# Loops over the batches written out, with all waits on constants

### What is the reference?

```python
# attention: q, k, v, f_logit are (4, 8, 768, 48)
f = 1 / (1 + exp(-f_logit))
for t in range(S):
    state = f[:, :, t, :, None] * state + einsum('bhd,bhe->bhde', k[:, :, t], v[:, :, t])
    y[:, :, t] = einsum('bhd,bhde->bhe', q[:, :, t], state)
# first layer: x is (4, 768, 384), rank 32
u = x + (x.T @ U @ V).T
x = u + relu(u @ w_ch1) @ w_ch2
# second layer
theta = x @ w_theta
y = w_tok_r @ (x * cos(theta)) + w_tok_i @ (x * sin(theta))
u = x + y
out = u + relu(u @ w_ch)
```

### What was edited?

Every `Fori` over the batches becomes a Python loop, so the bodies are written out three times for each engine and the batch number is a Python number. Every wait and address in them becomes a constant. The test that told "batch 0" from "a register" becomes the helper `later`. The fallback path behind `If(g_flag > 0)` keeps its loops; it isn't taken with these inputs.

```diff
+def later(batch):
+
+    return not isinstance(batch, int) or batch > 0
...
-                if c == 2 and not isinstance(a, int):
+                if c == 2 and later(a):
                     sp.wait_ge(pe_y, C * a)
-                elif c >= 3 or not isinstance(a, int):
+                elif c >= 3 or later(a):
...
-            with sp.Fori(0, B - 1) as b:
+            for b in range(B - 1):
                 for c in range(C):
                     load_chunk(b + 1, c)
...
-            with pool.Fori(0, B - 1) as b:
+            for b in range(B - 1):
                 second_pool(b, second(False))
...
-            with pe.Fori(0, B - 1) as b:
+            for b in range(B - 1):
                 for ahead, step in iteration(True):
                     if step[0] in ATTENTION_KINDS:
                         attention(b + 1, step)
                     elif step in R_INDEX:
                         lead(b + ahead, step)
                     else:
                         mix_mlp(b, step)
...
-            with pe.Fori(0, B - 1) as b:
+            for b in range(B - 1):
                 for step in second(False):
                     second_pe(b, step, 1)
```

More of the change, by code:

```diff
@@ L442, in load_x2 @@
                 rows = slice(k * P, (k + 1) * P)
-                if not isinstance(b, int):
+                if later(b):
                     sp.wait_ge(pool_z, C * b - C + k + 1)
@@ L536, in _ @@
             first(0)
-            with pool.Fori(1, B) as b:
+            for b in range(1, B):
                 first(b)
@@ L579, in attention @@
                     act.wait_ge(pe_r, r_done(a, "f", c))
-                    if c >= 2 or not isinstance(a, int):
+                    if c >= 2 or later(a):
                         act.wait_ge(dve_r, r_done(a, "k", c - 2))
@@ L586, in attention @@
                     act.wait_ge(dve_g, C * a + c + 1)
-                    if c >= 3 or not isinstance(a, int):
+                    if c >= 3 or later(a):
                         act.wait_ge(dve_s, NST * a + max(c - 2, 0))
@@ L598, in attention @@
                     act.wait_ge(pe_y, C * a + c + 1)
-                    if not isinstance(a, int):
+                    if later(a):
                         act.wait_ge(dve_r, r_done(a, "v", c - C))
@@ L695, in _ @@
             act.wait_ge(pool_w, 6)
-            with act.Fori(0, B - 1) as b:
+            for b in range(B - 1):
                 for ahead, step in iteration(True):
@@ L941, in _ @@
                 lead(0, step)
-            with dve.Fori(0, B - 1) as b:
+            for b in range(B - 1):
                 for ahead, step in iteration(True):
@@ L983, in attention @@
                 kind, c = step
-                begun = not isinstance(a, int) or a > 0
+                begun = later(a)
                 slot, n = c % 2, C * a + c
```

### What did one profiled run look like?

How to read it: one execution, slowest core, us unless ns; L and a number is a source line. 1 busy time by engine, 2 the same in 40 slices (tenths; PEclk the granted TensorE clock), 3 DMA queues, 4 the chain that set the end, 5 groups by cost and what they waited for, 6 DMA issues and landing times.

```text
span 781.0 us, 14751 instructions
## 1 busy us (share of the span) xinstructions
PE 728.9 (93%) x5625; PEld 695.1 (89%) x5625; DVE 400.2 (51%) x767; ACT 290.0 (37%) x469; POOL 125.8 (16%) x99
## 2 busy tenths in 40 slices
PE   3567699999999999999999999997999999999998
PEld 2335599999999999999999999996999999999998
DVE  3578456474256564265664341365446356346315
ACT  5555145443044452064361130336233223333311
POOL 1554000000000000000000000006443442341430
PEclk9868989999999999999999999999999999999999
DMA  9996405241005341014400063003003202202101
GB/s 166 219 260 113 81 14 91 52 92 33 21 22 92 63 81 32 24 38 73 81 12 2 31 224 140 1 21 126 28 11 112 61 10 88 73 20 67 55 1 60
DMA packets 123734, 54.48 MB, mean 70 GB/s; under 512 B 104000, under 2 KB 121664, under 8 KB 123680
## 3 DMA queue, kind: packets, MB, share of 16 engines
q1 hardware_dynamic: 120224, 48.97, 28.6%
q10 hardware_dynamic: 3456, 4.72, 1.8%
HBM read 44.24 MB, written 9.44 MB: 69 GB/s over the span
## 4 chain that ended last, share of the span: by engine, by line
PE 84%; DMA 6%; DVE 3%; ACT 3%; issue 2%; SPq 1%; POOLq 0%; DVEq 0%; ACTq 0%
PE bank L978 22%; PE bank L980 21%; PE bank L979 21%; DMA gate_raw<-in_f_logit_dram 6%; PE bank L1022 3%; PE bank L1046 2%; PE bank L1005 2%; PE bank L1143 2%; PE bank L1068 2%; PE bank L1040 2%; ACT gate_exp L672 1%; PE bank L1077 1%; PE bank L1055 1%; PE bank L1015 1%; PE bank L996 1%
## 5 line engine op out<-in xcount | busy, mean ns | idle before, releaser
L548 POOL TENSOR_TENSOR zf<-xa,sincos 128x384 f32<-128x384 f32 x48 | 49.3, 1048 | 570.3 <-PE bank L980 461.4
L978 PE MATMUL bank<-uth,w1h 128*128 128x384 f32 x288 | 101.7, 353 | 2.6 <-DVE utl L810 1.2
L978 PE MATMUL bank<-w2h,hh 128*128 128x384 f32 x288 | 101.4, 352 | 0.0
L978 PE MATMUL bank<-zh,wth 128*128 128x384 f32 x288 | 99.7, 346 | 0.0
L980 PE MATMUL bank<-uth,w1l 128*128 128x384 f32 x288 | 97.6, 339 | 0.0
L979 PE MATMUL bank<-utl,w1h 128*128 128x384 f32 x288 | 97.4, 338 | 0.0
L980 PE MATMUL bank<-zh,wtl 128*128 128x384 f32 x288 | 96.9, 336 | 0.0
L979 PE MATMUL bank<-zl,wth 128*128 128x384 f32 x288 | 96.7, 336 | 0.0
L980 PE MATMUL bank<-w2h,hl 128*128 128x384 f32 x288 | 96.6, 335 | 0.0
L979 PE MATMUL bank<-w2l,hh 128*128 128x384 f32 x288 | 96.4, 335 | 0.0
L619 ACT ACTIVATE hh<-bank 128x384 fp32r<-128x384 f32 x96 | 46.9, 488 | 128.7 <-PE bank L980 128.6
(11 more groups left out here) (119 smaller groups left out, 1315.3 us busy)
## 6 DMA issues: line engine op xcount, KB each, us to landing
f_in<-in_f_logit_dram SPq DMA_DIRECT2D x24, 192.0 KB, 4.2
q_in<-in_q_dram SPq DMA_DIRECT2D x24, 192.0 KB, 3.2
k_in<-in_k_dram SPq DMA_DIRECT2D x24, 192.0 KB, 3.9
v_in<-in_v_dram SPq DMA_DIRECT2D x24, 192.0 KB, 4.3
gate_raw<-in_f_logit_dram SPq DMA_DIRECT2D x4, 1152.0 KB, 11.3
w_raw<-in_moe_w_ch_dram SPq DMA_DIRECT2D x6, 768.0 KB, 6.7
x_spill<-x_out ACTq DMA_DIRECT2D x24, 192.0 KB, 2.0
xa<-x_spill SPq DMA_DIRECT2D x24, 192.0 KB, 3.1
```

Source lines behind the costliest of these rows:

```text
L548: ins = pool.tensor_tensor(zf[:, k % 2, i, :], xa[:, k % C, :], sincos[k % 2][:, i, :], ALU.mult)
L978: pe.matmul(out_ap, wh, xh, start=start, stop=False)
```

### What were the times without the change?

| | |
|---|---|
| measured time | 786.05 us (783.94 to 786.39) |
| time of the profiled execution | 782.62 us |
| its span in the trace | 781.0 us, 14751 instructions |
| PE busy | 728.9 us, 93%, 5625 matmuls |
| DVE busy | 400.2 us, 51% |
| ACT busy | 290.0 us, 37% |
| POOL busy | 125.8 us, 16% |
| PE busy in 200 to 300 us and 300 to 400 us | 98.74 us and 99.20 us of 100 |
| PE busy in 600 to 700 us | 100.00 us of 100 |
| share of PE in the chain that ended last | 84% |

### Did it help?

New time over old: 0.9948, so faster.

The kernel with the loops written out takes 780.96 us, the median of 7 runs (779.64 to 782.31), against 786.05 us for the kernel before (783.14 to 788.94 in the 7 runs that stand beside them). The ratio is 0.9948 with a 95% interval of 0.9926 to 0.9969, so 0.52% or 4.1 us less (0.0052 x 786.05), with an interval of 2.4 to 5.8 us.

The account below looks back on a forecast made before the run. The prediction took TensorE to bound both loops. It added 1.72 us at the first loop's jumps and 0.3 us for register waits to 2.0 us, so 786.05 - 2.0 = 784.0 us, with a range of 781.5 to 786.6 us.

Parts of the forecast that it names:

- the jumps of the first loop: At TensorE's two jumps back in the first loop, gaps of 1.09 and 0.63 us above the pitch go, 1.72 us together.
- nothing to gain at the second loop's jumps: At the second loop's jump, matmul starts are 0.18 us apart, the ordinary pitch, so no time is saved there.
- TensorE's waits on registers: In the first loop, they cost TensorE hardly more than waits on constants; 0.3 us was added for them.
- 33 places: Places in the first loop where TensorE waits on registers, at perhaps 0.01 to 0.04 us more each.
- cheaper register arithmetic on the other engines changes nothing that the end sees: In both loops, loads, VectorE and ScalarE end in time, so cheaper register arithmetic on them gains nothing at the end.
- the sum of idle time: In stretches of the first loop, TensorE is busy over 98% of the time, idle about one microsecond per iteration.
- within 0.3%: Outcome class for the whole kernel: time changes by no more than 0.3% either way, chance 0.51.
- the one that had 0.39: Outcome class for the whole kernel: faster by over 0.3%, chance 0.39.

### Why the gain was twice as large as forecast

**The outcome and its cause.** Writing out the loops made the kernel 0.52% faster (0.26% to 0.74%), 4.1 us. It comes from the first loop alone: with the first loop alone written out the ratio was 0.9947, with the second alone 1.0002. Measured between the starts of the same two of TensorE's matmuls, the stretch of the first loop took 412.86 us before and 408.26 us after. Two unrelated costs go from it, of about the same size. One is TensorE's stall at its two jumps back: with TensorE alone written out the stretch was 2.18 us shorter, of which 1.92 us at the jumps. The other is ScalarE's table loads (of the function tables for logarithm and exponential) that began too late: with all loops kept and only the order of two waits of ScalarE swapped, the same stretch was 2.39 us shorter. The two add to 4.57 us, and the whole change took 4.60 us from it. The stretch of the second loop gives 0.86 us back, for 3.7 us in all.

**Right: the jumps of the first loop.** The prediction read their price from the distance of matmul starts, 1.09 and 0.63 us above the pitch, 1.72 us together. Both seams fell to 0.17 us. The matmul after each jump also came 0.10 us late, which the prediction left out, so the jumps were worth 1.92 us against this trace. The price is not fixed: in three other kernels that kept TensorE's first loop the two distances added up to 1.76, 1.79 and 2.05 us, against 2.06 us here.

**Right: nothing to gain at the second loop's jumps.** Starts at that seam were 0.18 us apart before and are 0.18 us apart now.

**Right: TensorE's waits on registers cost it nearly nothing.** The prediction gave them 0.3 us, the low end of its own 33 places at 0.01 to 0.04 us. With TensorE alone written out, 0.26 us are left when the jumps are taken away. That the size fits is luck: 0.24 us of it fall at one place per batch, ahead of the transposes of `kd` (VectorE's scaled keys), and at the other places nothing was seen.

**Wrong: "cheaper register arithmetic on the other engines changes nothing that the end sees".** This is the step that failed. The prediction went by the sum of idle time, about one microsecond per iteration, and took VectorE and ScalarE to end in time. It put the gain from those engines at nothing. With all engines but TensorE written out the stretch of the first loop was 2.89 us shorter, 0.30 us of it at jumps that happened to be cheaper in that trace, so some 2.6 us. The signs were in the profile before: TensorE waited 1.0 us in three waits for VectorE's `kd`, and its starts there were 0.66 to 0.67 us apart in place of 0.17 us. The chain to kd goes from VectorE's scans over ScalarE's table load of 1.28 us and a logarithm, a second table load and an exponential, back to VectorE. The words "register arithmetic" also missed what the registers do. They moved a wait. Where a register instruction stands between two waits, to work out the value of the second, it carries the wait written first, and the engine's own instruction the one written last. With two constant waits the engine's instruction carries the one written first, and the other stands on an instruction ahead. So with registers the table load of each batch's first logarithm stood behind the scans, in the first turn, from 114.51 us (ScalarE free) to 114.92 us. Written out, ScalarE is free at 117.20 us and loads at 117.22 us. The distance into `kd` fell from 0.67 to 0.18 us three times (1.47 us), and that between the transposes of q and k, which wait for another such load, from 0.25 to 0.11 us six times (1.18 us with the matmul behind each). In the profile a table load with idle time ahead of it, put down to another engine, was the mark of it.

**Not foreseen: the second part slows down.** It took 0.86 us more, and 0.86 us more also with the second loop alone written out. Once per batch TensorE's start before the angle product is 0.43 us behind the matmul ahead of it in place of 0.18 us. With ScalarE's and GpSimd's second loop kept as loops it was 0.17 us again and the stretch took 230.40 us in place of 231.61 us. Written out, these two engines begin 0.06 and 0.09 us later after the wait that ends last: ScalarE 0.09 us after VectorE's angle in place of 0.03 us, GpSimd 0.17 us after the sines in place of 0.08 us. In the trace that wait stands on the instruction itself in the loop, and on a semaphore instruction ahead of it when written out. The delays add up in a ring of waits (VectorE's angle, ScalarE's sines, GpSimd's products, and VectorE's next step, which GpSimd holds up) that turns once per chunk. That this ring turns the small delays into 0.25 us at TensorE is read from the timelines; no run changed the waits alone.

**The number.** The forecast of 784.0 us was 2.0 us under 786.05 us. The ratio gives 782.0 us (0.9948 x 786.05), inside the range of 781.5 to 786.6 us, and the median of the runs after was 780.96 us, half a microsecond under the lower bound of the range; the runs of before alone spread from 783.1 to 788.9 us, more than the whole effect. That the range held is in part luck: 2.6 us of gain were put at nothing, and the loss of 0.86 us, also unforeseen, took a third of it back. The likeliest class, "within 0.3%" with 0.51, did not come; 0.52% lies in the one that had 0.39.

**Why one loop's jump stalls TensorE and the other's doesn't.** The traces show that the second loop's instructions are not fetched again: from 600 to 730 us the kernel with loops moved no packet of TensorE's instruction queue (q8). It is TensorE's, since it moved six packets there in the four kernels that have TensorE's second loop written out and none in the four that keep it, whatever the other engines do. The view of the transfers in that stretch, written out, has

```profile
q8 instruction: 6, 0.10, 0.3%
```

while in the first loop of the kernel before the view from 100 to 212 us has the first of these lines, and the one from 206 to 220 us, around the jump, the second:

```profile
q8 instruction: 8, 0.13, 0.5%
```

```profile
q8 instruction: 2, 0.03, 1.3%
```

So the first loop's body of 1020 matmuls is fetched anew in every turn, and the second's of 360 matmuls stays on the chip. The fetching alone isn't the price: written out, the queue moved 8 or 9 packets per turn too (9 or 10 as a loop), and the starts at the seams are 0.17 us apart. The times say that at the jump TensorE waits for one of them. In the four kernels that kept TensorE's first loop, at all eight jumps, a packet began 1.75 to 1.82 us before the last matmul's start, took 0.93 to 1.47 us, and the first matmul behind the jump started 1.60 to 1.67 us after the packet's end. The distance follows the packet: 0.77 us with the shortest, 1.25 and 1.26 us with the two longest (1.47 and 1.39 us). The Trainium skill (Advanced Engine Details and Errata, ISA Cache) gives TensorE 128 KB for instructions in lines of 16 KB, but also "Only 2 cache lines!". An estimate with the Trainium skill's 16 KB and 256 instructions per line: at 128 bytes for a weight load with its matmul (the queue moved 0.74 MB for 5625 such pairs and some waits) the first body has over 130 KB and the second about 46 KB. The trace agrees with the 128 KB, since a body of 46 KB would not stay in two lines of 16 KB. The same page of the Trainium skill (Control Flow Timing) puts a branch that is always taken at about 51 ns and a compare-and-branch at about 108 ns. The 0.57 to 1.09 us above the pitch here are far above both, so what is paid is not the branch itself. No run changed the length of a loop's body, so that the length decides whether the jump waits is likely and not shown.

### What carries over to other kernels?

Read the price of a loop from the distance of the starts on the busiest engine at its seam: it was 0.57 to 1.09 us above the pitch where the instructions had to be fetched again and nothing where the body was short. Before writing out code, look in the trace at which instruction carries each wait, and see that the wait that ends last stands on the engine's own instruction and not ahead of a table load. How to get it there depends on the form. With a register instruction between the two waits it had to be written last, and two moved waits took as much from the first loop's stretch as writing out TensorE's program. With two constant waits it had to be written first: in the attention of batch 0, where all waits are constants, the same swap made three logarithms begin 1.37 us after the scans in place of 0.03 us. And an engine that is busy 37% of the time can set the pace once per batch; follow each short wait of the busy engine back through all engines before calling them "in time".

### What did the runs show of the hardware?

VectorE's step that takes SBUF into SBUF (`turn<-turn`) lasted 1.62 us in one place and 1.17 us in the other, though it does the same work. It took 0.36 us where no subtraction of GpSimd was running when it began. Where one was, it ended 0.21 or 0.22 us after that one's end, in all 42 cases of three traces (before, after, and after with ScalarE's and GpSimd's second loop kept). The timeline of GpSimd in the kernel after, beside the VectorE line that ran from 571.08 to 572.70 us:

```profile
570.63 1.85 POOL L563 TENSOR_TENSOR zl<-zf,zh 128x768 fp32r<-128x768 f32 x1 [0.96 <-ACT zh L658]
```

and with two engines' loops kept, where VectorE ended at 571.05 us:

```profile
568.99 1.85 POOL L563 TENSOR_TENSOR zl<-zf,zh 128x768 fp32r<-128x768 f32 x1 [0.96 <-ACT zh L658]
```

That agrees with what the Trainium skill (SBUF — State Buffer, Terms) says of the two engines' shared port pair: it is held for a whole instruction, and "the loser **fully blocks**". So a delay of GpSimd reaches VectorE with no semaphore between them. Also new to me was that an instruction begins sooner after a wait that it carries itself (0.03 us on ScalarE, 0.08 us on GpSimd) than after one that stands on a semaphore instruction ahead of it (0.09 and 0.17 us).
